# Retention output decay: applied to the queries on GpSimd from the fourth chunk on, with ScalarE carrying the output out of PSUM

### What is the reference?

```python
def _attn_ref(q, k, v):                      # each (2, 8, 768, 64)
    gamma = 1.0 - 2.0 ** (-5.0 - np.arange(H))
    scale = 1.0 / np.sqrt(D)
    for t in range(S):
        state = gamma * state + k[:, :, t] (outer) v[:, :, t]
        y[:, :, t] = scale * (q[:, :, t] @ state)

# x = y with the heads side by side, (2, 768, 512)
theta = x @ w_theta
zr, zi = x * cos(theta), x * sin(theta)
u = x + (w_tok_r @ zr + w_tok_i @ zi)        # mixing over tokens
u = u + relu(u @ w_ch)
# then two more dense blocks (tokens: 768-256-768, channels: 512-1536-512)
```

### What was edited?

From the fourth chunk on (chunk 3 and later) the queries are multiplied in place by the output decay, on GpSimd, before the scores and the carried outputs read them. For this a second table of the decays, laid out as the queries are, is loaded right after chunk 3. `finish_x` on VectorE is left out for these chunks. ScalarE copies the outputs from PSUM into x (`scaled_x`), ahead of its rounding of x. The scores of a chunk wait for the multiplied queries, and `weigh` waits for the outputs of the chunk before, a wait that `finish_x` had covered.

```diff
+            query_decay = sb("query_decay", [P, DM], within=early)
...
@@ sync engine, for g in range(2, NG)
                 load_chunk(g)
                 if g == 2:
                     sp.wait_ge(chunk_in[1], 16)
+                elif g == EARLY:
+                    sp.dma_start(query_decay[:, :], consts[:, N_CONST:N_CONST + DM]).then_inc(query_decay_in, 16)
...
@@ gpsimd
+            def decay_queries(g):
+                queries = qkv_in[:, g % NQ, 0:DM]
+                if g == EARLY:
+                    pool.wait_ge(query_decay_in, 16)
+                pool.wait_ge(chunk_in[g % NQ], 16 * (g // NQ + 1))
+                pool.tensor_tensor(queries, queries, query_decay[:, :], ALU.mult).then_inc(query_ready, 1)
...
             for g in range(NG + 2):
+                if EARLY <= g + 1 < NG:
+                    decay_queries(g + 1)
                 if g + 1 < NG:
                     decay_keys(g + 1)
                 if g < NG:
...
@@ scalar
+            def scaled_x(g):
+                act.wait_ge(y_ready, g + 1)
+                to = res[:, g // NC, :, g % NC * P:(g % NC + 1) * P].rearrange("p (r m) t -> p r m t", r=2)
+                y = ps[:, BK_Y:BK_Y + 2, 0:2 * P].rearrange("p r (m t) -> p r m t", m=2)
+                act.activation(to, y, ACT.Copy).then_inc(x_ready, 1)
...
             for g in range(NG + 2):
+                if EARLY <= g < NG:
+                    scaled_x(g)
                 if g < NG:
                     x_high(g)
...
@@ vector
             def weigh(g):
                 dve.wait_ge(score_ready, 2 * (g + 1))
+                if g > EARLY:
+
+                    dve.wait_ge(y_ready, g)
...
                 elif g < NG:
-                    finish_x(g)
                     if g + 1 < NG:
                         weigh(g + 1)
                     advance_state(g)
...
@@ tensor, scores(g)
                     pe.wait_ge(prob_ready, g)
+                    if g >= EARLY:
+                        pe.wait_ge(query_ready, g - EARLY + 1)
...
@@ _constants
-    c = np.zeros((P, N_CONST), np.float64)
+    c = np.zeros((P, N_CONST + DM), np.float64)
...
+                first = N_CONST + (2 * m + half) * P
+                c[r * HP:(r + 1) * HP, first:first + P] = decay[h]
```

More of the change, by code:

```diff
@@ L319, in retention_mixer_mlp @@
         decay_in = sem("decay_in")
+        query_decay_in = sem("query_decay_in")
+        query_ready = sem("query_ready")
         causal_ready = sem("causal_ready")
```

### What does the profiler show before the change?

One profiled execution on the slowest core, in us unless ns is written; L12 is line 12 of the kernel. 1 busy time (PEld: TensorE's weight loads), 2 busy tenths in 40 slices (PEclk: granted clock), 3 DMA queues, 4 the chain that ended last, 5 costly groups with the idle time before them and its releaser, 6 DMA issues.

```text
span 418.5 us, 7453 instructions
## 1 busy us (share of the span) xinstructions
PE 412.0 (98%) x3028; PEld 394.2 (94%) x3028; DVE 300.2 (72%) x416; ACT 179.1 (43%) x273; POOL 124.4 (30%) x119
## 2 busy tenths in 40 slices
PE   7999999999999999999999999999999999999997
PEld 5788888899999999999989999999999999999996
DVE  3798998689999996244434984766446898998841
ACT  1365565745445547111222277134336743355500
POOL 1343352210300004998250017199350100000000
PEclk9999999999999999999999999999999999999999
DMA  7966769630594013001110330001023966420121
GB/s 300 422 244 228 300 207 210 124 106 2 153 228 172 11 41 103 0 2 50 52 50 2 150 152 0 1 7 46 0 75 114 339 153 133 94 77 19 58 85 65
DMA packets 12480, 47.86 MB, mean 114 GB/s; under 512 B 1184, under 2 KB 3360, under 8 KB 10656
## 3 DMA queue, kind: packets, MB, share of 16 engines
q1 hardware_dynamic: 9488, 33.03, 21.5%
q0 software_dynamic: 2816, 14.16, 14.9%
q10 hardware_dynamic: 144, 0.21, 0.2%
HBM read 41.10 MB, written 6.29 MB: 113 GB/s over the span
## 4 chain that ended last, share of the span: by engine, by line
PE 95%; issue 2%; DMA 1%; POOL 1%; DVE 1%; SPq 0%; POOLq 0%; DVEq 0%
PE ps L1261 86%; PE ps L1330 2%; PE ps L1344 2%; PE ps L1284 1%; DMA qkv_in<-qkv 1%; PE ps L1434 1%; PE ps L1317 1%; PE ps L1301 1%; POOL k_dec L574 1%; DVE prob L909 0%; DVE res L928 0%; POOL carried L583 0%; DVE total L1196 0%; DVE state L922 0%; SPq L487 0%
## 5 line engine op out<-in xcount | busy, mean ns | idle before, releaser
L1261 PE MATMUL ps<-tw,zs 128*128 128x384 f32 x504 | 88.1, 335 | 0.0
L1261 PEld LDWEIGHTS ps<-tw,zs 128*128 128x128 f32 x504 | 87.4, 188 | 0.1
L1261 PE MATMUL ps<-h_ops_c,w_even 128*128 128x384 f32 x288 | 50.6, 334 | 0.0
L1261 PEld LDWEIGHTS ps<-h_ops_c,w_even 128*128 128x128 f32 x288 | 50.0, 188 | 0.0
L1261 PE MATMUL ps<-u_a,w 128*128 128x384 f32 x210 | 39.9, 334 | 0.0
L1261 PE MATMUL ps<-u_b,w 128*128 128x384 f32 x210 | 39.9, 334 | 0.0
L713 ACT ACTIVATE zs<-z 128x768 fp32r<-128x768 f32 x28 | 23.6, 845 | 34.7 <-PE ps L1261 34.7
L1261 PEld LDWEIGHTS ps<-u_b,w 128*128 128x128 f32 x210 | 36.7, 188 | 0.0
L1261 PEld LDWEIGHTS ps<-u_a,w 128*128 128x128 f32 x210 | 36.7, 188 | 0.0
L1261 PE MATMUL ps<-ut,w_sq 128*128 128x384 f32 x192 | 35.5, 338 | 0.0
L1261 PEld LDWEIGHTS ps<-ut,w_sq 128*128 128x128 f32 x192 | 33.0, 188 | 0.0
(11 more groups left out here) (142 smaller groups left out, 775.1 us busy)
## 6 DMA issues: line engine op xcount, KB each, us to landing
qkv_in<-qkv SPq DMA_DIRECT2D x11, 1024.0 KB, 5.3
raw<-tok POOLq DMA_DIRECT2D x7, 1152.0 KB, 9.0
stage<-weights SPq DMA_DIRECT2D x11, 512.0 KB, 3.3
w_raw<-ch POOLq DMA_DIRECT2D x6, 768.0 KB, 7.1
cols_out<-res SPq DMA_DIRECT2D x2, 1536.0 KB, 5.2
total<-cols_out SPq DMA_DIRECT2D x4, 768.0 KB, 11.3
cols_out<-total SPq DMA_DIRECT2D x16, 192.0 KB, 1.8
raw<-tok SPq DMA_DIRECT2D x6, 384.0 KB, 6.2
```

The costliest lines, as they stand in the source:

```text
L1261: mm = pe.matmul(dst, left(l), right(r), start=first and n == 0, stop=last and n == 2, skip_group_check=True)
```

### How fast was the old version?

| | |
|---|---|
| measured time | 420.45 us, median of 3 runs (420.05 to 420.74) |
| profiled execution, own time | 420.27 us |
| its span | 418.5 us |
| TensorE matmul (PE) busy | 412.0 us, 98% of the span |
| TensorE weight load (PEld) busy | 394.2 us, 94% |
| VectorE (DVE) busy | 300.2 us, 72% |
| ScalarE (ACT) busy | 179.1 us, 43% |
| GpSimd (POOL) busy | 124.4 us, 30% |
| TensorE in the chain that ended last | 95% |

### What happened to the run time?

Run time stayed within half a per cent, up by 0.45%.

| | before | changed |
|---|---|---|
| measured, median of 7 runs each | 420.26 us (420.01 to 420.74) | 422.35 us (421.31 to 422.65) |
| ratio | | 1.0045 (95% interval 1.0033 to 1.0056) |
| span of the profiled execution | 418.5 us | 420.7 us |
| VectorE busy | 300.2 us | 302.4 us |
| GpSimd busy | 124.4 us | 135.8 us |

The account below looks back on a forecast made before the run. The prediction took TensorE to bound the stage, with the added work hidden in steady chunks. Delays at the fourth chunk's scores and transposes summed to +0.2 to +0.8 us: 420.45 + 0.55 makes 421.0 us, range 420.2 to 422.2.

Parts of the forecast that it names:

- TensorE bounds the stage, and nothing gives lost time back: From 27 us on, TensorE is busy 6.00 of every 6.00 us, so no later idle time recovers a delay.
- Steady chunks hide the multiply: In steady chunks GpSimd's added multiply, about 1.04 us, is hidden, running 1.5 us or more ahead of the score matmuls.
- The scores of chunk 3 wait 0.2 to 0.3 us: At the fourth chunk the query multiply runs from about 20.2 to 21.3 us; scores due at 21.06 wait 0.2 to 0.3.
- The table's landing 0.8 us behind the chunk: The 262 KB decay table lands behind the fourth chunk, taking 0.8 us at 318 GB/s, and so delays its query multiply.
- The key multiply and the carried state, forecast 1.7 us later: Behind the fourth chunk's query multiply, both end about 1.7 us later than 20.47 + 1.06 us; VectorE waits to finish x.
- The sine products then stall the transposes by 0 to 0.5 us: VectorE's sine products end near 27.8 to 28.2 us instead of 25.99; transposes starting at 27.96 lose 0 to 0.5 us.
- The sum, +0.2 to +0.8 us, 421.0 us: Whole kernel: the fourth chunk's score wait and the transposes' stall add 0.2 to 0.8 us; 420.45 + 0.55 makes 421.0.
- The largest chance, 0.60, was on the same time: Whole kernel: chances of 0.04 faster, 0.60 same and 0.36 slower.
- The strongest way to the other side: Slower past the bound: the late carried state also stalls the fifth and sixth chunks, giving 422.0 us; no separate chance given.

### Why the forecast had the direction of its sum right and its size wrong

**The main cause.** The kernel got slower by 0.45% (422.35 us against 420.26) because GpSimd now multiplies the queries. Without that multiply, and with all the rest of the change in place, the kernel takes 420.5 us (ratio 1.0004). The multiply costs in two ways. It makes the scores of the fourth chunk (chunk 3) wait 0.72 us; with the decay table loaded ahead of that chunk instead of behind it the kernel takes 421.03 us. And it holds up VectorE's low part of x (x minus its rounded high part), which reads two tiles in SBUF: from 0.87 us it grows to 1.62 us on average, until TensorE waits 0.62 us for VectorE; with that low part read from PSUM the kernel takes 421.37 us. With both cures it takes 420.47 us, the time before (ratio 0.9994).

**TensorE bounds the stage, and nothing gives lost time back.** Right. All that TensorE lost near 22 and 65 us, about 1.7 us with slower scores of chunk 11 (1.02 us instead of 0.65), is in the end time.

**Steady chunks hide the multiply.** Wrong, and the step that failed most: the forecast put this term at nothing. It priced it by GpSimd's free time and by how far ahead of the scores it runs, "1.5 us or more", which no row showed; in the changed kernel the multiply ends between 0.2 and 2.2 us ahead of them. Above all it did not ask what GpSimd's longer work does to VectorE beside it. The kernel before showed it: low parts from 0.68 to 1.62 us for one form, the long ones all beside GpSimd multiplies, and VectorE busy for 6.00 us of 6 from 45 to 51 us. The change takes 6.2 us from VectorE and gives 8.2 us back in held-up low parts.

This is what the Trainium skill states in "SBUF — State Buffer", section "Who interferes with whom": a VectorE instruction with two inputs in SBUF contends with a GpSimd instruction that reads SBUF, and one with at most one SBUF input, outside the two-port modes, does not. The runs agree: 1.62 us for the one form, 0.68 for the other (first input from PSUM), with the same GpSimd work beside them. The same section of the Trainium skill says that the order of issue decides which engine is blocked. As far as recorded starts show that order, the measurement says otherwise here: the low part recorded from 47.95 us was held up by GpSimd multiplies recorded from 47.98 and from 49.23, both behind it, and ended at 50.84.

**The scores of chunk 3 wait 0.2 to 0.3 us.** Right mechanism, wrong size: 0.72 us. The table's landing 0.8 us behind the chunk was about right (0.6). The mis-sized term is the multiply: forecast at 1.04 us, by the key multiply, it took 1.77 us there. Undisturbed it takes 1.28 to 1.30 us. The rest fits a low part of VectorE that starts 0.04 us earlier and goes first: in four executions with the table behind the chunk the multiply ended 1.13 us after that low part did, whether it had taken 1.39 or 1.77 us. The key multiply and the carried state, forecast 1.7 us later, came 1.8 us later when the 0.4 us of chance in this execution is taken off.

**The sine products then stall the transposes by 0 to 0.5 us.** The lower end held. They ended 0.9 us ahead of the transposes, since these too had moved back. The upper end did not follow from the forecast's own times either: products that end by 28.2 us hold up transposes that start at 27.96 by 0.24 us, not 0.5.

**The sum, +0.2 to +0.8 us, 421.0 us.** Too low: the two measurements of the changed kernel were +2.1 and +1.8 us. The range ended at 422.2 us, just below the median of 422.35, and that it came so near is luck: no part of it was meant for a hold-up of VectorE. The largest chance, 0.60, was on the same time, and the forecast doesn't say how wide that is; 0.45% is within 2%, but clear of the noise. The strongest way to the other side, 422.0 us by a late carried state stalling the next chunks, comes near in time but by a mechanism that did not occur: no chunk between 30 and 60 us stalls TensorE.

**What stays open.** With the multiply beginning only at chunk 5 the kernel takes 421.11 us, but its profiled execution shows 0.2 us of stall at most. Which wait makes up the rest of its median was not seen. The slow scores of chunk 11 have no shown cause: they stay at 0.94 us with the low part read from PSUM and at 1.02 us with the table loaded ahead, and are back at 0.66 us with both, and at 0.65 us with GpSimd's issues of its transfers moved behind its multiplies.

### What carries over to other kernels?

An engine with free time is not a free place for work: look at which instructions of the neighbour engine vary in length for one form, and beside what. If VectorE's instructions with two inputs in SBUF are long whenever GpSimd multiplies, a multiply moved to GpSimd can be paid for by VectorE; reading one operand from PSUM, if it still lies there, took VectorE out of that here. And price the first use of a new table by when it lands: loaded ahead of the data it is used with, it cost nothing here.

### What did the runs show of the hardware?

- In the changed kernel, the row of GpSimd multiplies behind a transfer that GpSimd has just issued treats VectorE worse than others. Elsewhere a held-up low part waits for the GpSimd multiply that is running and then goes ahead of the next (0.97 to 1.50 us). Right behind an issue it waited for two or three GpSimd multiplies in a row (2.89, 3.96, 2.95 us). With the issues moved behind the multiplies the same three took 1.13, 0.68 and 1.55 us, and the kernel 420.94 us instead of 422.35. It is no firm rule: in the kernel before, one of two low parts behind an issue waited for two multiplies (1.62 us), and the other went ahead of the second (1.34 us). Why an issue has this effect is not shown.
- Which of two overlapping instructions goes first can settle a wait on a third engine. The queries' multiply of chunk 3 took 1.28 us when it started ahead of VectorE's low part, which then took 1.01 us, and 1.77 us when it started 0.04 us behind it.
- GpSimd's multiply of 512 elements took 1.04 us with a broadcast second input (the keys) and 1.28 to 1.30 us with two full inputs (the queries).
- A low part of VectorE beside a GpSimd fill, which reads nothing, took 0.68 us; beside a GpSimd multiply, at the same place, 1.17 us. Right behind an issue the low parts beside a fill took 2.16, 2.78 and 0.68 us.
